# Padding a small constant buffer from 584 to 1024 bytes, so that later buffers move by 440 bytes

## The diff under test

The buffer `mask_s` is allocated with 256 floats (1024 bytes) per partition instead of 146. The load fills only the first 146 of them, and every view of the buffer is the one of before. `x_hi`, `x_lo`, `stage` and `ident`, allocated ahead of it, stay where they are; every buffer allocated behind it moves up by 440 bytes. No instruction is added or removed.

```diff
@@ -42,6 +42,7 @@
 HROWS = 2 * MROWS
 BROWS = D + MROWS
 MCOLS = 4 * HROWS + 2
+LINE = 128
 
@@ -99,7 +100,7 @@
         x_lo = sb("x_lo", [P, KC, B * S], F32R)
         stage = sb("stage", [P, 2, CH])
         ident = sb("ident", [P, P])
-        mask_s = sb("mask_s", [P, MCOLS])
+        mask_s = sb("mask_s", [P, 2 * LINE])
         proj_s = mask_s[:, 0:4 * HROWS].rearrange("p (s r) -> p s r", s=2)
         row_const = mask_s[:, 4 * HROWS:MCOLS]
@@ -243,7 +244,7 @@
-            sp.dma_start(mask_s[:, :], mask_consts[:, :]).then_inc(const_loaded, 16)
+            sp.dma_start(mask_s[:, 0:MCOLS], mask_consts[:, :]).then_inc(const_loaded, 16)
             load_pair(0)
```

## The program it belongs to

```python
# q, k, v: (2, 8, 768, 64); proj: (64, 6)
q_bits, k_bits = q @ proj > 0, k @ proj > 0
mask = bucket(q_bits)[:, :, :, None] == bucket(k_bits)[:, :, None, :]
scores = where(mask, q @ k.T / sqrt(64), -1e9)
attn = softmax(scores) @ v
x = attn.transpose(0, 2, 1, 3).reshape(1536, 512)
# w_in: (512, 2048), w_out: (2048, 512)
h = x @ w_in;   g = where(h >= 1, h, where(h <= -1, 0, (h + 1) ** 2 / 4));  x = g @ w_out
h = x @ w_in2;  g = h - tanh(h);                                            out = g @ w_out2
```

## Baseline

| | before |
|---|---|
| time, median of 3 (lowest, highest) | 793.65 us (793.64, 794.2) |
| profiled execution: time, span | 793.87 us, 792.0 us |
| mean granted TensorE clock | 0.994 |
| TensorE matmuls busy | 767.6 us, 97% of the span |
| VectorE, ScalarE, GpSimd busy | 423.0, 356.5, 327.2 us |
| chain that ended last: PE, POOL, DVE, ACT, DMA | 81%, 5%, 3%, 3%, 2% |

### Its profile

How to read it: one execution, slowest core, us unless ns; L and a number is a source line. 1 busy time by engine, 2 the same in 40 slices (tenths; PEclk the granted TensorE clock), 3 DMA queues, 4 the chain that set the end, 5 groups by cost and what they waited for, 6 DMA issues and landing times.

```text
span 792.0 us, 11765 instructions
## 1 busy us (share of the span) xinstructions
PE 767.6 (97%) x3712; PEld 638.6 (81%) x3712; DVE 423.0 (53%) x757; ACT 356.5 (45%) x701; POOL 327.2 (41%) x267
## 2 busy tenths in 40 slices
PE   4999999999999999999999999999999999999998
PEld 2888888888888888878887888878888888888886
DVE  2899999999997665443334455551223221231213
ACT  2889888889885333342333323331212221221212
POOL 4789889889899994000000276760000000000000
PEclk8899999999999999999999999999999999999999
DMA  6633523423232342000000023220001000010001
GB/s 191 171 114 105 160 75 114 151 80 115 67 106 63 124 134 81 0 1 1 0 1 0 26 80 106 80 80 1 0 1 52 2 0 0 0 53 0 0 0 53
DMA packets 17864, 47.25 MB, mean 60 GB/s; under 512 B 2288, under 2 KB 4464, under 8 KB 17840
## 3 DMA queue, kind: packets, MB, share of 16 engines
q1 hardware_dynamic: 17840, 46.94, 18.8%
HBM read 38.87 MB, written 3.15 MB: 53 GB/s over the span
## 4 chain that ended last, share of the span: by engine, by line
PE 81%; POOL 5%; issue 4%; DVE 3%; ACT 3%; DMA 2%; SPq 1%; DVEq 0%; POOLq 0%; ACTq 0%
PE ps L497 34%; PE ps L574 30%; PE ps L474 5%; PE ps L488 5%; PE ps L460 3%; PE ps L463 3%; PE ps L431 2%; POOL probs L354 2%; POOL k_b L339 1%; ACT probs L619 1%; DMA k_raw<-kk 1%; DVE g_raw L813 1%; ACT g_hi L701 1%; DVE row_den L743 1%; POOL q_b L311 1%
## 5 line engine op out<-in xcount | busy, mean ns | idle before, releaser
L497 PE MATMUL ps<-x_hi,w 128*128 (+1 forms) x768 | 255.2, 397 | 0.0
L821 DVE TENSOR_TENSOR g_lo<-g_raw,g_hi 128x512 fp32r<-128x512 f32 x96 | 72.9, 759 | 269.1 <-ACT g_hi L701 269.1
L701 ACT ACTIVATE g_hi<-g_raw 128x512 fp32r<-128x512 f32 x96 | 60.7, 632 | 296.2 <-PE ps L574 270.2
L497 PEld LDWEIGHTS ps<-x_hi,w 128*128 128x128 f32 x768 | 144.5, 188 | 33.8
L497 PE MATMUL ps<-x_lo,w 128*128 (+1 forms) x384 | 152.2, 396 | 0.0
L574 PE MATMUL ps<-g_hi,w 128*128 128x512 f32 x384 | 125.6, 391 | 2.5 <-DVE g_lo L821 2.5
L574 PE MATMUL ps<-w,g_hi 128*128 128x512 f32 x384 | 118.7, 390 | 0.0
L311 POOL TENSOR_SCALAR w<-stage 128x1024 fp32r<-128x1024 f32 x32 | 38.8, 1212 | 164.5 <-PE ps L574 161.9
L751 DVE TENSOR_TENSOR p_lo<-ps,p_hi 128x384 fp32r<-128x384 f32 x192 | 98.0, 552 | 9.3 <-ACT p_hi L629 7.5
L354 POOL TENSOR_SCALAR probs<-probs,row_inv 128x768 f32<-128x768 f32 x96 | 86.9, 910 | 23.9 <-DVE row_inv L745 23.0
L629 ACT ACTIVATE p_hi<-ps 128x384 fp32r<-128x384 f32 x192 | 84.9, 489 | 24.5 <-PE ps L474 22.3
(11 more groups left out here) (48 smaller groups left out, 905.2 us busy)
## 6 DMA issues: line engine op xcount, KB each, us to landing
stage<-weights SPq DMA_DIRECT2D x32, 512.0 KB, 3.3
qk_raw<-qk SPq DMA_DIRECT2D x16, 384.0 KB, 3.5
q_raw<-qq SPq DMA_DIRECT2D x16, 384.0 KB, 3.2
k_raw<-kk SPq DMA_DIRECT2D x16, 384.0 KB, 3.8
q_a<-q_b SPq DMA_DIRECT2D x16, 192.0 KB
v_raw<-v SPq DMA_DIRECT2D x16, 192.0 KB, 2.6
out<-stage SPq DMA_DIRECT2D x12, 256.0 KB, 2.1
q_b<-bits SPq DMA_DIRECT2D x16, 54.0 KB
```

Source lines behind the costliest of these rows:

```text
L497: last = nc.tensor.matmul(ps[:, f % H_BANKS, :], w[:, f, wp, k * P:(k + 1) * P], xs[:, k, bass.ds(t * TOK, TOK)], start=(k == 0 and wp == ...
L701: nc.scalar.activation(g_hi[:, slot, :], g_raw[:, slot, :], ACT.Copy).then_inc(g_hi_ready, 1)
L821: nc.vector.tensor_tensor(g_lo[:, slot, :], g_raw[:, slot, :], g_hi[:, slot, :].bitcast(F32), ALU.subtract).then_inc(g_split, 1)
```

## Expected

From 345 us to the end TensorE sets the pace; 96 dozens of L497 x 0.08 us = 7.7 us off 793.6 gives about 786, with something lost to early waits 787 us, range 784.5 to 797.

## Measured

Change in run time: -1.1%.

| | before | after |
|---|---|---|
| time, median (lowest, highest) | 793.64 us (793.5, 794.2) | 784.93 us (784.72, 785.66) |
| profiled execution: time, span | 793.87, 792.0 us | 784.89, 783.0 us |
| TensorE matmuls busy | 767.6 us | 757.5 us |
| VectorE, ScalarE, GpSimd busy | 423.0, 356.5, 327.2 us | 422.3, 356.3, 327.2 us |

The ratio is 0.9889, 95% interval 0.9877 to 0.9902: 8.7 us faster. TensorE's busy time fell by 10.1 us, that of the other engines by at most 0.7 us.

The account below looks back on a forecast made before the run.

Parts of the forecast that it names:

- the differing offsets cost: L497 streams x (offset 0) against w (offset 72); the difference costs 0.08 us per 12 matmuls, which padding removes; faster, 0.40.
- something the padding leaves alone: The L497 gap comes from accumulation length in one bank or x's place in memory; time stays near 793.6 us.
- The size: 1,152 matmuls of L497, 96 dozens at 0.08 us: 7.7 us, all on the chain, about 786 us.
- stretches where TensorE waits: The first part, where TensorE waits for other engines; something of the gain may be lost there, so 787 us.
- no change: The outcome of a time within 0.2%, chance 0.38.
- the attention gives nothing: Before 345 us operands mostly share one offset already; nothing was counted there.
- The slower side: A streamed operand at offset 0 is slow: L574's dozens rise to 2.81 us, 7.7 us more, 801.3 us; slower, 0.22.
- The offsets: Within 512 bytes, x stays at 0 while w and the g buffers move from 72 to 0.
- the frame of 512 bytes: Buffer offsets, such as those of x and w, were counted within 512 bytes.

## Looking back

### Why the prediction was right, and where its reasons were off

The cause of the 8.7 us: in both feed-forward layers the matmuls of the first product (the hidden line, L497, half of the 2,304) streamed x against stationary w that began 96 bytes away within 256, and twelve of them took 2.81 us; the padding brought both to the same offset and the same twelve take 2.72 us. From the first hidden matmul to the last the kernel needed 519.2 us instead of 528.4. The other half, the matmuls of the second product (the project line, L574), streams or holds g and w, which share their offset before and after: 2.73 and 2.72 us for twelve.

**That the differing offsets cost: right, and shown.** The prediction took the slower spacing of the one line whose operands began at different offsets as its cause. Moving only g by 96 bytes put the other line at 2.81 us a dozen and the kernel at 794.05 us, all of the gain lost. Moving only x by 96 bytes, with w and g as the change has them, gave 2.81 us and 795.24 us. That also rules out that one operand's own place or alignment is what counts: x on a 64-byte boundary and w off it, and the reverse, both cost the hidden line its 2.81 us. The prediction also allowed that the gap came from something the padding leaves alone, the length of accumulation in one bank or the place of x; that is wrong, since the hidden matmuls fell to 2.72 us with both untouched.

**The size: a quarter too small.** 0.08 us a dozen for 96 dozens gave 7.7 us, of which 1 us was taken back for stretches where TensorE waits: the forecast of 787 us is a gain of 6.7, the measured one is 8.7. The 784.93 us lie 0.4 us inside the faster end of the stated range, and the chances held "faster" (0.40) hardly likelier than "no change" (0.38), so the direction was favoured and not foreseen with confidence. The hidden dozen fell by 0.09 us, and the project dozen by 0.01, a term that the prediction put at nothing without a word; 96 x 0.10 = 9.6 us by rounded rows, 9.2 us by the first and last start, so that some 0.4 us and not 1 can have gone to waits. The missing term has a pattern: in every kernel with one line's operands apart, the other line, at one offset, took 2.73 to 2.76 us instead of 2.72, and the excess lay in its first matmuls (in the kernel before, the first three distances of a project dozen were 230 to 233 ns and the others 225 to 228).

**That the attention gives nothing: right.** With only the attention's buffers put back to their offset of before, the kernel took 784.85 us. Some operands there do differ in offset before the change, as the prediction's "mostly" allows: the 576 transposes use the identity, which stays, with the attention's probabilities, which move; their mean duration was 279 ns before and 277 after.

**The slower side (a streamed operand at the new offset is the slow case): wrong, by the result itself.** After the change x, w and g are all at the same offset and both lines take 2.72 us. With 384 more bytes ahead of them all, so that they begin at 0 within 512 instead of 128, the kernel took 784.40 us beside 784.63 for the changed one on the same chip, no difference.

**The offsets: wrong in number, without effect.** The prediction had 0 and 72 bytes; they were 128 and 224, since allocation starts at 16,512 and rounds to 32 bytes. The difference was 96, and 32, 64, 96 and 128 bytes all cost 0.07 to 0.09 us a dozen, so little hung on it; 72 itself was not tried. The sum was taken from the measured dozens and not from the bytes, which is why the wrong number did no harm. And the frame of 512 bytes was too wide: at 256 bytes apart the kernel took 784.94 us, as with no difference.

**What stays open is the mechanism.** That weight loads and streams get in each other's way is a natural reading, as the weight loads run beside the matmuls (636.5 of 783.0 us busy). But with each hidden matmul split into two of 256 columns, the kernel with 96 bytes between x and w took 797.49 us and the one with both at the same offset 800.76: the sign turned. A fixed toll per load or per column is thus excluded; where in the stream the next load falls was not varied alone, nor was it tried whether the two operands of one matmul count or the stream and the next matmul's weights. Why a line at one offset is slow in its first matmuls is open too.

On this the Trainium skill, "TensorE: Matmul & The Clock Gate", section "Step-by-step: what each phase is for", says that the next tile's weights load through a read port of their own and take no SBUF bandwidth from the running matmul; "SBUF — State Buffer", section "Who interferes with whom", has PE never wait on anyone. The measurements differ in what they lead one to expect: at a granted clock of 1.00, and with no instruction changed, the distance between matmuls went from 2.81 / 12 = 234 ns to 2.72 / 12 = 227 ns with the addresses alone. No run shows that a weight load is what the running matmul waits for, so the sentence on the ports is not refuted; what the runs show is that addresses in SBUF belong in an estimate of TensorE's pace.

### What to carry to other kernels

Where TensorE sets the pace with back-to-back fp32r matmuls of 512 columns, compare the spacing of lines of equal shape in the chain of waits; if one is slower by some 7 ns a matmul, print the addresses of its two operands and pad a small buffer so that both begin at the same offset within 256 bytes. This rests on one kernel. Here one odd-sized constant buffer of 584 bytes cost 1.1% of the kernel. Measure it in the very stream of the kernel: with hidden matmuls of 256 columns the layout with x and w at one offset was 0.4% slower than the other.

### What was not expected of the hardware

- SBUF addresses alone change the pace of TensorE: 227 ns a matmul of 512 columns with both operands at one offset, 232 to 234 ns with 32, 64, 96 or 128 bytes between them, 227 ns again at 256 bytes.
- The pace is even as well: in all six profiled executions of the four layouts with both lines at one offset (or 256 bytes apart), every matmul from 642 to 690 us followed the one before by 226 or 227 ns, and the feed-forward stretch took 519.2 or 519.3 us. With 96 or 128 bytes between x and w the hidden matmuls followed at 224 to 240 ns.
- A line pays behind another: with g moved by 96 bytes, the hidden line, whose own operands were at one offset, took 2.76 us a dozen in layer 0, where the project line's stationary operand began below the streamed one, and 2.73 in layer 1, where it began above. The excess lies in its first two to eight matmuls. Operands apart are not needed for it: behind hidden matmuls of 256 columns, with all operands at one offset, the project dozen took 2.75 us.
- Splitting 512 columns into twice 256, with operands at one offset, changes the distance from 226.7 ns to twice 120: 13.3 ns for the matmul added. By estimate from these two figures alone, 256 columns take 106.7 ns, one column a cycle of 2.4 GHz, and each matmul another 13 ns, in both sizes.
